# Attention in blocks of two steps, with both maxima in a row and the first pair's preparation split over three engines

## The chip, the cores and the metric

The kernel runs on one core of a Trainium2 chip. The engines are TensorE (PE, with its weight loads as PEld), VectorE (DVE), ScalarE (ACT), GpSimd (POOL) and SyncE (SP), which issues DMAs. The metric is the device time of one launch in microseconds (us). Before the change it is 756.32, the median of three runs.

## The reference

Three stages in one launch. The change touches the first, attention with buckets:

```
q_bits = (q @ proj) > 0 ; k_bits = (k @ proj) > 0      # 6 bits, a bucket number per token
mask   = q_bucket[:, None] == k_bucket[None, :]
scores = where(mask, q @ k.T / 8, -1e9)
attn   = exp(scores - max) / (sum + 1e-9)
out    = attn @ v                                      # 16 heads, 768 tokens, head size 64, fp32
```

The second stage routes each token to one of 8 experts (an argmax, kept or renewed by a gate) and runs two matrix products for it. The third mixes tokens and channels with sine and cosine waves. Inputs are fp32.

## The kernel before

The 16 heads are worked on in 8 pairs. A step g (0 to 95) is one tile of 128 queries of one head: pair g // 12, head a = g % 2 of the pair, tile t = g % 12 // 2 (`place`, L105). Each step has:

- `score` (L363), TensorE: four matmuls into one of two PSUM tiles `scores[g % 2]`, two from q_aug and k_aug (64 rows of high parts and 12 rows of signs, which add a large negative number where the buckets differ), two from q_hl and k_lh (the high and low parts of the split of an fp32 product). It waits until the exponential of step g - 2 has read the tile.
- `maximum` (L272), DVE: the row's maximum by a reduction (L275), a flag `match` (L279) and the bias of the exponential (L281, a scalar_tensor_tensor whose two inputs are both `neg_max`).
- `exponential` (L216), ScalarE: `probs[g % 3]` from the scores, and the row's total.
- `turn` (L381), TensorE: six transposes of probs into the only `turned` tile. It waits for the exponential of its step and for the eviction of the step before (`s_ev`).
- `evict` (L207), ScalarE: `turned` into probs_t in SBUF.
- `products` (L390), TensorE: probs_t times v into pv, for one of six tiles of keys.
Once in six steps pv is copied to SBUF (`evict_out`, L284, DVE), turned back into `side` (`turn_out`, L403, TensorE), and divided by the totals (`normalise`, L298, DVE). Once a pair `reciprocals` (L290).

Nothing plans this: each engine runs a program written out by hand, in order, and semaphores join them. TensorE's loop (L416) has in step g: score(g), turn(g - 2), and, where g is odd, products of two key tiles (8 matmuls). ScalarE's (L225): evict(g - 2), exponential(g). DVE's (L320): maximum(g), and then what n = g % 12 asks for.

While a pair runs, the next one is prepared. GpSimd (L189) starts when the last score of the previous pair is done, and makes for each head q_hl (scaled q, rounded to fp32r, L168), the high part of k in k_aug (L174) and in k_lh (L176), and the low part of k (L183, a subtraction). DVE makes q_aug at n = 1 and 4 (`q_augment`, L252) and the low part of q at n = 3 and 10 (`q_low`, L257). TensorE projects q at n = 5 and k at n = 7 on proj (`project`, L344) into `side`; DVE turns the projections into signs at n = 5, 6 (q of the two heads) and 7, 8 (k) (`signs`, L263). `side_free` (L355) keeps TensorE from overwriting `side` before the signs and the normalising that read it are done: it waits on `s_bits` and `s_norm`.

The first pair is prepared ahead of the loop. SP loads q of head 0, proj, q of head 1; ScalarE's queue loads k of both. ScalarE makes q_hl and the high half of k_lh of both heads (L202). DVE makes for head 0 k_aug, q_aug, the low part of q, the low part of k, then the signs of q and k, and then the same for head 1 without the low part of k, which GpSimd makes (L186). The first score waits for all eight sign instructions (L369).

Behind the last step the loops run on (TURN_LAG 15 steps) until all turns, products and outputs are done; then the routing stage begins.

Of the kernel before, what the change touches and what calls it, by code (L numbers as in the profile page):

```python
# [4 lines left out]
F32 = mybir.dt.float32  # L5
# [4 lines left out]
ALU = mybir.AluOpType  # L10
ACT = mybir.ActivationFunctionType
# [3 lines left out]
B, H, S, D = 2, 8, 768, 64  # L15
# [9 lines left out]
SCALE = 1.0 / 8.0  # L25
# [16 lines left out]
def attention(nc, ctx, qT, kT, v, proj, x_all, ident, zeros, load_routing, clear):  # L42
# [72 lines left out]

    @block.sync
    def _(sp):
        load_rows(sp, q_raw, qT, 0, 0)
        sp.dma_start(proj_raw[:], proj).then_inc(s_const_ld, 16)
        load_rows(sp, q_raw, qT, 0, 1)  # L120

        def load_qk(pair, a):
            load_rows(sp, q_raw, qT, pair, a)
            load_rows(sp, k_raw, kT, pair, a)

        def load_v(pair):
            for a in range(2):
                sp.dma_start(v_in[pair % 2][:, a, :, :],
                             v[2 * pair + a, :, :].rearrange("(t p) d -> p t d", p=P)).then_inc(s_v[pair % 2], 16)

        for a in range(2):
            load_qk(1, a)
        for pair in range(2):
            load_v(pair)
        load_routing(sp)
        sp.wait_ge(s_constp, 3)
        for n in range(2):
            clear(sp, None, n)
        for pair in range(NPAIRS):
            if pair + 2 < NPAIRS:  # L140
                sp.wait_ge(s_z, 2 * pair + 4)
                for a in range(2):
                    h = 2 * pair + a
                    sp.wait_ge(s_qaug, h + 1)
                    sp.wait_ge(s_qlo, h + 1)
                    sp.wait_ge(s_khi, h + 1)
                    sp.wait_ge(s_klo, h + 1)
                    load_qk(pair + 2, a)
            if pair > 0:
                for n in range(2):  # L150
                    clear(sp, pair - 1, n)
            if pair + 2 < NPAIRS:
                sp.wait_ge(s_pv, 2 * pair + 2)
                load_v(pair + 2)

    @block.gpsimd
    def _(pool):
        nc.gpsimd.memset(ident[:], 0.0).then_inc(s_constp, 1)
        pool.wait_ge(s_constp, 1)
        nc.gpsimd.affine_select(out=ident[:], in_=ident[:], compare_op=ALU.not_equal, fill=1.0, base=0,  # L160
                                pattern=[[-1, P]], channel_multiplier=1).then_inc(s_constp, 1)
        nc.gpsimd.memset(zeros[:], 0.0).then_inc(s_constp, 1)

        def q_high(pair, a):
            p = pair % 2
            pool.wait_ge(s_klo, 2 * pair + a)
            pool.wait_ge(s_qk[p][a], 32 * (pair // 2) + 32)
            nc.gpsimd.tensor_scalar(q_hl[p][a][:], q_raw[p][a][:], SCALE, None, ALU.mult).then_inc(s_qhi, 1)  # L168

        def k_high(pair, a):  # L170
            p = pair % 2
            pool.wait_ge(s_qk[p][a], 32 * (pair // 2) + 32)
            pool.wait_ge(s_qhi, 2 * pair + a + 1)
            nc.gpsimd.tensor_copy(k_aug[p][a][0:D, :], k_raw[p][a][0:D, :]).then_inc(s_kaug, 1)  # L174
            pool.wait_ge(s_kaug, 2 * pair + a + 1)
            nc.gpsimd.tensor_copy(k_lh[p][a][D:P, :], k_raw[p][a][D:P, :]).then_inc(s_khi, 1)  # L176

        def k_low(pair, a):
            p = pair % 2
            pool.wait_ge(s_kaug, 2 * pair + a + 1)  # L180
            if pair > 0:
                pool.wait_ge(s_khi, 2 * pair + a + 1)
            nc.gpsimd.tensor_tensor(k_lh[p][a][0:D, :], k_raw[p][a][0:D, :], k_aug[p][a][0:D, :].bitcast(F32),  # L183
                                    ALU.subtract).then_inc(s_klo, 1)

        k_low(0, 1)  # L186
        pool.wait_ge(s_qhi, 2)
        pool.wait_ge(s_khi, 2)
        for pair in range(NPAIRS):  # L189
            if pair + 1 < NPAIRS:  # L190
                if pair > 0:
                    pool.wait_ge(s_sc, 12 * pair)
                for a in range(2):
                    q_high(pair + 1, a)
                    k_high(pair + 1, a)
                    k_low(pair + 1, a)

    @block.scalar
    def _(act):
        for a in range(2):  # L200
            load_rows(act, k_raw, kT, 0, a)
        for a in range(2):  # L202
            act.wait_ge(s_qk[0][a], 32)
            nc.scalar.activation(q_hl[0][a][:], q_raw[0][a][:], ACT.Copy, scale=SCALE).then_inc(s_qhi, 1)
            nc.scalar.copy(k_lh[0][a][D:P, :], k_raw[0][a][D:P, :]).then_inc(s_khi, 1)

        def evict(g):  # L207
            pair, a, t = place(g)
            j = g // 6
            act.wait_ge(s_tp, g + 1)  # L210
            if g % 6 == 0 and j >= 2:
                act.wait_ge(s_pv, j - 1)
            nc.scalar.copy(probs_t[j % 2][:, a, :, t % 3 * P:(t % 3 + 1) * P].rearrange("k (b n) q -> k b n q", b=2),  # L213
                           turned[:, :, 0:HALF].rearrange("k b (n q) -> k b n q", n=3)).then_inc(s_ev, 1)

        def exponential(g):  # L216
            pair, a, t = place(g)
            act.wait_ge(s_max, 2 * g + 2)
            if g >= 3:
                act.wait_ge(s_tp, g - 2)  # L220
            nc.scalar.activation(probs[g % 3][:].rearrange("p (b n) -> p b n", b=2), scores[g % 2][:, :, 0:HALF], ACT.Exp,  # L221
                                 bias=bias[:, pair, a, t:t + 1], scale=match[:, pair, a, t:t + 1],
                                 accum_out=total[:, pair, a, t:t + 1]).then_inc(s_exp, 1)

        for g in range(STEPS + TURN_LAG):  # L225
            if 0 <= g - T_LAG < STEPS:
                evict(g - T_LAG)
            if g < STEPS:
                exponential(g)

    @block.vector
    def _(dve):
# [65 lines left out]
        def normalise(j):  # L298
# [5 lines left out]
                                    recip[:, :, tiles].rearrange("q a t -> q t a").unsqueeze(3).to_broadcast([P, 3, 2, D]),  # L304
                                    ALU.mult).then_inc(s_norm, 1)

        for a in range(2):
            dve.wait_ge(s_qk[0][a], 32)
            nc.vector.tensor_copy(k_aug[0][a][0:D, :], k_raw[0][a][0:D, :]).then_inc(s_kaug, 1)
            q_augment(0, a)  # L310
            q_low(0, a)
            if a == 0:
                dve.wait_ge(s_kaug, 1)
                nc.vector.tensor_tensor(k_lh[0][0][0:D, :], k_raw[0][0][0:D, :], k_aug[0][0][0:D, :].bitcast(F32),
                                        ALU.subtract).then_inc(s_klo, 1)
            for of_k in range(2):
                dve.wait_ge(s_z, 2 * a + of_k + 1)
                signs(0, a, of_k, (side, pv)[of_k])

        for g in range(STEPS + TURN_LAG):  # L320
            pair, n = divmod(g, 12)
            if g >= EVICT_LAG and (g - EVICT_LAG) % 6 == 0 and (g - EVICT_LAG) // 6 < PARTS_OF_PAIRS:
                evict_out((g - EVICT_LAG) // 6)
            if g < STEPS:
                maximum(g)
                if pair + 1 < NPAIRS:
                    if n in (3, 10):
                        q_low(pair + 1, n // 6)
                    if n in (1, 4):
                        if n == 1 and pair > 0:  # L330
                            dve.wait_ge(s_sc, 12 * pair)
                        q_augment(pair + 1, n // 4)
                    if n in (Q_AT, K_AT):
                        dve.wait_ge(s_z, 2 * pair + 4 + n // K_AT + 1)
                    if n in (Q_AT, Q_AT + 1, K_AT, K_AT + 1):
                        signs(pair + 1, (n - Q_AT) % 2, n // K_AT, side)
            if n == 2 and 0 < pair <= NPAIRS:
                reciprocals(pair - 1)
            if g >= TURN_LAG and (g - TURN_LAG) % 6 == 0 and (g - TURN_LAG) // 6 < PARTS_OF_PAIRS:
                normalise((g - TURN_LAG) // 6)  # L340

    @block.tensor
    def _(pe):
# [19 lines left out]
        def score(g):  # L363
# [2 lines left out]
            if g >= 2:  # L366
                pe.wait_ge(s_exp, g - 1)
            if g % 12 < 2:
                pe.wait_ge(s_bits, 8 * pair + 8)  # L369
                pe.wait_ge(s_qlo, 2 * pair + a + 1)  # L370
                pe.wait_ge(s_khi, 2 * pair + a + 1)
                pe.wait_ge(s_klo, 2 * pair + a + 1)
# [42 lines left out]

        for g in range(STEPS + TURN_LAG):  # L416
            pair, n = divmod(g, 12)
            if g < STEPS:
                score(g)
            if 0 <= g - T_LAG < STEPS:  # L420
                turn(g - T_LAG)
            if 0 <= g - PV_LAG < STEPS and g % 2 == 1:
                for m in (g - PV_LAG - 1, g - PV_LAG):
                    products(*divmod(m, 6))
            if pair + 1 < NPAIRS and n in (Q_AT, K_AT):
                side_free(g)
                for a in range(2):
# [982 lines left out]
```

## Time and profile before

| | |
|---|---|
| median of 3 runs | 756.32 us (755.98 to 756.4) |
| the profiled execution's own time | 756.28 us |
| its span | 754.5 us |
| attention, first load to last normalising | 0.8 to 273.6 us of the span |
| TensorE busy | 649.6 us (86%) |
| DVE, ScalarE, GpSimd busy | 441.1, 350.2, 290.3 us |
| mean granted clock of TensorE | 0.937 |

How to read it: the trace is one execution. Times in rows count from the span's start. A row of the timeline gives the start, the duration of what is merged in it, the engine, the source line, the operation, output <- input, the count, and in brackets how long the engine was idle ahead of it and what released it. Busy time is not the same as a bound: matmuls are pipelined and overlap with weight loads, so an engine's next start tells more than its share.

### The profile page before, as it was taken

What the parts mean: (1) busy time and instruction counts of PE and PEld (TensorE: products, weight loads), DVE (VectorE), ACT (ScalarE), POOL (GpSimd) and SP (SyncE); (2) the same over time, 40 slices, a digit from 0 to 9 for tenths busy, and PEclk for the clock granted to TensorE, in tenths of its full rate; (3) what the DMA queues carried; (4) which work ended last, traced back from release to release, by engine and by line L of the source; (5) the groups of instructions that cost most, each with busy time, mean ns of one, the idle gap of its engine ahead of it and who ended that gap; (6) DMA issues with size and microseconds to landing.
All of it is one profiled execution on the core that took longest, in us unless ns stands there. A gap on an engine that the chain in (4) does not pass through costs nothing. (4 is left out here: it accounts for less than half of the span.)

```text
span 754.5 us, 10408 instructions
## 1 busy us (share of the span) xinstructions
PE 649.6 (86%) x3742; PEld 513.0 (68%) x3743; DVE 441.1 (58%) x736; ACT 350.2 (46%) x528; POOL 290.3 (38%) x163
## 2 busy tenths in 40 slices
PE   2899999999999979207999999999477899799998
PEld 0666666666666659107889998899365678678886
DVE  6788888888886421703466545561368885632222
ACT  2677676776767723004245543451245554622100
POOL 3360632605420026252366444660255655733300
PEclk9999999999999995557999999999888999989999
DMA  9103261541615035244676566711442102122311
GB/s 297 53 1 120 97 217 25 193 145 73 217 57 189 1 149 214 83 172 164 223 252 217 201 212 232 250 45 42 142 173 77 56 1 84 42 84 84 111 43 56
DMA packets 50975, 96.09 MB, mean 127 GB/s; under 512 B 16624, under 2 KB 16624, under 8 KB 50928
## 3 DMA queue, kind: packets, MB, share of 16 engines
q1 hardware_dynamic: 48720, 88.38, 34.4%
q0 software_dynamic: 1920, 6.29, 2.4%
q10 hardware_dynamic: 288, 0.79, 0.3%
q8 instruction: 30, 0.49, 0.3%
q14 instruction: 17, 0.14, 0.1%
HBM read 69.23 MB, written 26.21 MB: 127 GB/s over the span
## 5 line engine op out<-in xcount | busy, mean ns | idle before, releaser
L835 POOL TENSOR_TENSOR w_lo<-stage,w_hi 128x1024 fp32r<-128x1024 f32 x28 | 85.2, 3064 | 86.7 <-ACT w_hi L830 86.7
L221 ACT ACTIVATE probs<-scores,bias,match 128x768 f32<-128x768 f32 x96 | 95.5, 994 | 43.6 <-DVE bias L281 43.6
L275 DVE TENSOR_REDUCE neg_max<-scores 128x1 f32<-128x768 f32 x96 | 91.2, 950 | 22.4 <-PE scores L377 19.8
L213 ACT COPY probs_t<-turned 128x768 f32<-128x768 f32 x96 | 76.5, 797 | 39.2 <-PE turned L386 38.0
L386 PE MATMUL turned<-ident,probs 128*128 128x128 f32 x576 | 81.2, 278 | 9.7 <-ACT probs_t L213 9.6
L386 PEld LDWEIGHTS turned<-ident,probs 128*128 128x128 f32 x576 | 66.0, 142 | 24.8 <-issue 23.0
L924 PE MATMUL up<-xt_hi,w_hi 128*128 128x256 f32 x256 | 73.4, 287 | 3.6 <-DVE xt_lo L877 2.0
L168 POOL TENSOR_SCALAR q_hl<-q_raw 128x768 fp32r<-128x768 f32 x14 | 33.5, 2394 | 111.0 <-PE scores L377 110.1
L924 PE MATMUL up<-xt_hi,w_lo 128*128 128x256 f32 x256 | 73.1, 286 | 0.0
L924 PE MATMUL up<-xt_lo,w_hi 128*128 128x256 f32 x256 | 73.1, 286 | 0.0
L398 PE MATMUL pv<-probs_t,v_in 128*64 128x384 f32 x384 | 72.3, 498 | 0.8 <-DVE out_t L288 0.8
L377 PE MATMUL scores<-k_aug,q_aug 76*128 76x384 f32 x192 | 60.1, 395 | 11.6 <-DVE k_aug L268 9.0
L1262 PE MATMUL y<-z_hi,wt_hi 128*128 128x512 f32 x144 | 58.1, 403 | 8.7 <-POOL wt_lo L1046 5.9
L835 DVE TENSOR_TENSOR w_lo<-stage,w_hi 128x1024 fp32r<-128x1024 f32 x28 | 54.3, 1940 | 6.0 <-ACT w_hi L830 5.3
L1262 PE MATMUL y<-z_lo,wt_hi 128*128 128x512 f32 x144 | 57.3, 398 | 0.0
L1262 PE MATMUL y<-z_hi,wt_lo 128*128 128x512 f32 x144 | 57.0, 396 | 0.0
L830 ACT CAST w_hi<-stage 128x1024 fp32r<-128x1024 f32 x56 | 55.7, 1046 | 0.0
L377 PEld LDWEIGHTS scores<-k_aug,q_aug 76*128 76x128 f32 x192 | 30.0, 196 | 36.1 <-issue 18.5
L863 ACT ACTIVATE ht_hi<-up 128x512 fp32r<-128x512 f32 x32 | 19.2, 600 | 73.6 <-PE up L924 73.6
L1052 POOL TENSOR_TENSOR z<-z,x_tok 128x512 f32<-128x512 f32 x24 | 35.4, 1496 | 46.5 <-ACT z L1108 46.5
L924 PEld LDWEIGHTS up<-xt_hi,w_hi 128*128 128x128 f32 x256 | 49.9, 195 | 2.7 <-DVE xt_lo L877 2.4
L1046 POOL TENSOR_TENSOR wt_lo<-wt_raw,wt_hi 128x1536 fp32r<-128x1536 f32 x11 | 39.4, 3584 | 31.6 <-ACT wt_hi L1076 31.6
(161 smaller groups left out, 1377.5 us busy)
## 6 DMA issues: line engine op xcount, KB each, us to landing
stage<-in_w SPq DMA_DIRECT2D x64, 512.0 KB, 4.8
wt_raw<-in_w_tok SPq DMA_DIRECT2D x12, 768.0 KB, 4.4
x_slots<-zeros SPq DMA_DIRECT2D x7, 1024.0 KB, 8.9
y_slots<-zeros SPq DMA_DIRECT2D x7, 1024.0 KB, 11.2
q_raw<-in_qT SPq DMA_DIRECT2D x16, 384.0 KB, 5.3
k_raw<-in_kT SPq DMA_DIRECT2D x14, 384.0 KB, 6.0
x_in<-x_slots SPq DMA_DIRECT2D x10, 512.0 KB, 5.0
y_slots<-y_out SPq DMA_DIRECT2D x8, 512.0 KB, 2.8
```

What stands on the lines that cost most here:

```text
L213: nc.scalar.copy(probs_t[j % 2][:, a, :, t % 3 * P:(t % 3 + 1) * P].rearrange("k (b n) q -> k b n q", b=2), turned[:, :, 0:HALF].rearrange ...
L221: nc.scalar.activation(probs[g % 3][:].rearrange("p (b n) -> p b n", b=2), scores[g % 2][:, :, 0:HALF], ACT.Exp, bias=bias[:, pair, a, t:t ...
L275: nc.vector.tensor_reduce(neg_max[:, pair, a, t:t + 1], scores[g % 2][:, :, 0:HALF], AX.XY, ALU.max, negate=True).then_inc(s_neg, 1)
L377: last = nc.tensor.matmul(scores[g % 2][:, half, 0:HALF], qq[:, rows], kk[:, half * HALF:half * HALF + HALF], start=n == 0, stop=n == 1)
L386: last = nc.tensor.transpose(turned[:, k // 3, k % 3 * P:(k % 3 + 1) * P], probs[g % 3][:, k * P:(k + 1) * P], ident[:])
L398: last = nc.tensor.matmul(pv[a * D:(a + 1) * D, 0:HALF], v_in[pair % 2][:, a, k, :], probs_t[j % 2][:, a, k, :], start=k == 0, stop=k == T ...
L830: nc.scalar.copy(w_hi[w][:, r, :], stage[:, r, :]).then_inc(s_wh, 1)
L835: name.tensor_tensor(w_lo[w][:, r, :], stage[:, r, :], w_hi[w][:, r, :].bitcast(F32), ALU.subtract).then_inc(done, 1)
L924: last = nc.tensor.matmul(up[f // 2][:, f % 2, :], (w_hi, w_lo)[b][w][:, k, f * P:(f + 1) * P], (xt_hi, xt_lo)[a][:, k, :], start=k == 0 a ...
L1046: nc.gpsimd.tensor_tensor(wt_lo[i % 3][:], wt_raw[:], wt_hi[i % 3][:].bitcast(F32), ALU.subtract).then_inc(s_wtl, 1)
L1052: nc.gpsimd.tensor_tensor(z[m][c % 2][:], z[m][c % 2][:], x_tok[:, c, :], ALU.mult).then_inc(s_z, 1)
L1262: last = nc.tensor.matmul(y[n % 4][:], (wt_hi, wt_lo)[a][n % 3][:, m, s, :], (z_hi, z_lo)[w][:, c, m, :], start=s == 0 and m == 1 and k == ...
```

## The change

Four edits: SP loads proj ahead of both q's. The first pair's preparation goes over three engines: DVE makes k_aug and q_aug of head 0 only and the low parts of q, ScalarE makes k_aug and q_aug of head 1 behind its four instructions, GpSimd makes the low part of k of both heads; the first score waits for the signs of its own head only. TensorE's loop has, in an even step, turn(g - 2), score(g), score(g + 1), and in an odd step turn(g - 2) and the products. DVE computes the maxima of g and g + 1 one behind the other in the even step, ahead of what else both steps ask for. ScalarE's loop is as before.

```diff
     def _(sp):
-        load_rows(sp, q_raw, qT, 0, 0)
         sp.dma_start(proj_raw[:], proj).then_inc(s_const_ld, 16)
-        load_rows(sp, q_raw, qT, 0, 1)
+        for a in range(2):
+            load_rows(sp, q_raw, qT, 0, a)
...
             if pair > 0:
                 pool.wait_ge(s_khi, 2 * pair + a + 1)
+            elif a == 1:
+                pool.wait_ge(s_klo, 1)
...
-        k_low(0, 1)
+        for a in range(2):
+            k_low(0, a)
...
+        act.wait_ge(s_kaug, 1)
+        nc.scalar.copy(k_aug[0][1][0:D, :], k_raw[0][1][0:D, :]).then_inc(s_kaug, 1)
+        act.wait_ge(s_qaug, 1)
+        nc.scalar.activation(q_aug[0][1][0:D, :], q_raw[0][1][0:D, :], ACT.Copy, scale=SCALE).then_inc(s_qaug, 1)
...
+        dve.wait_ge(s_qk[0][0], 32)
+        nc.vector.tensor_copy(k_aug[0][0][0:D, :], k_raw[0][0][0:D, :]).then_inc(s_kaug, 1)
+        q_augment(0, 0)
         for a in range(2):
-            dve.wait_ge(s_qk[0][a], 32)
-            nc.vector.tensor_copy(k_aug[0][a][0:D, :], k_raw[0][a][0:D, :]).then_inc(s_kaug, 1)
-            q_augment(0, a)
             q_low(0, a)
-            if a == 0:
-                dve.wait_ge(s_kaug, 1)
-                nc.vector.tensor_tensor(k_lh[0][0][0:D, :], k_raw[0][0][0:D, :], k_aug[0][0][0:D, :].bitcast(F32),
-                                        ALU.subtract).then_inc(s_klo, 1)
...
             if g < STEPS:
-                maximum(g)
+                if g % 2 == 0:
+                    maximum(g)
+                    maximum(g + 1)
...
             if g % 12 < 2:
-                pe.wait_ge(s_bits, 8 * pair + 8)
+                pe.wait_ge(s_bits, 8 * pair + (8 if pair > 0 else 4 * a + 4))
...
-            if g < STEPS:
-                score(g)
-            if 0 <= g - T_LAG < STEPS:
-                turn(g - T_LAG)
-            if 0 <= g - PV_LAG < STEPS and g % 2 == 1:
+            if g % 2 == 0:
+                if 0 <= g - T_LAG < STEPS:
+                    turn(g - T_LAG)
+                for m in (g, g + 1):
+                    if m < STEPS:
+                        score(m)
+            else:
+                if 0 <= g - T_LAG < STEPS:
+                    turn(g - T_LAG)
                 for m in (g - PV_LAG - 1, g - PV_LAG):
-                    products(*divmod(m, 6))
+                    if 0 <= m < STEPS:
+                        products(*divmod(m, 6))
```

## Rows read from the trace of the kernel before

**Rows 1.** Table by stretches: engines' busy time, granted clock (1.00 is 2.4 GHz), DMA.

```profile
core 0: us, PE busy (x) PEld busy (x) DVE busy (x) ACT busy (x) POOL busy (x), PEclk, DMA share, GB/s
...
60.00:120.00 60.00, 57.46 (x370) 37.44 (x366) 51.00 (x104) 42.26 (x72) 23.45 (x16) 1.00 0.41 137
264.00:274.00 10.00, 7.57 (x45) 3.42 (x46) 2.63 (x7) 0.80 (x1) 0.10 (x2) 1.00 0.00 0
```

**Rows 2.** Timeline, one block of the attention loop (start, duration, engine, line, operation).

```profile
168.89 0.96 DVE L275 TENSOR_REDUCE neg_max<-scores 128x1 f32<-128x768 f32 x1
...
170.14 0.99 ACT L221 ACTIVATE probs<-scores,bias,match 128x768 f32<-128x768 f32 x1 [0.19 <-DVE bias L281]
170.48 0.30 PEld L377 LDWEIGHTS scores<-k_aug,q_aug 76*128 76x128 f32 x2 [0.60 <-issue]
...
171.12 0.75 PEld L386 LDWEIGHTS turned<-ident,probs 128*128 128x128 f32 x6
...
171.49 0.96 DVE L275 TENSOR_REDUCE neg_max<-scores 128x1 f32<-128x768 f32 x1 [1.39 <-PE scores L377]
171.84 0.30 PEld L377 LDWEIGHTS scores<-k_aug,q_aug 76*128 76x128 f32 x2
...
172.14 0.80 ACT L213 COPY probs_t<-turned 128x768 f32<-128x768 f32 x1 [0.93 <-PE turned L386]
...
173.06 0.64 PEld L386 LDWEIGHTS turned<-ident,probs 128*128 128x128 f32 x6 [0.56 <-issue]
...
173.87 0.20 PEld L398 LDWEIGHTS pv<-probs_t,v_in 128*64 128x64 f32 x4 [0.17 <-issue]
...
175.31 0.30 PEld L377 LDWEIGHTS scores<-k_aug,q_aug 76*128 76x128 f32 x2 [0.60 <-issue]
```

**Rows 3.** Timeline, projection, signs and turned output of a pair.

```profile
154.19 0.12 PEld L350 LDWEIGHTS side<-q_raw,w_bits 64*12 64x12 f32 x8 [0.60 <-issue]
...
154.95 0.30 PEld L377 LDWEIGHTS scores<-k_aug,q_aug 76*128 76x128 f32 x2 [0.64 <-issue]
...
155.09 1.25 DVE L268 TENSOR_SCALAR q_aug<-side,thresh_q 12x384 fp32r<-12x384 f32 x2 [0.91 <-PE side L350]
...
165.37 0.31 PEld L406 LDWEIGHTS side<-ident,out_t 128*128 128x128 f32 x3 [0.60 <-DVE k_aug L268]
```

**Rows 4.** Timeline, GpSimd's preparation of a pair beside DVE's bias.

```profile
75.28 2.43 POOL L168 TENSOR_SCALAR q_hl<-q_raw 128x768 fp32r<-128x768 f32 x1 [18.57 <-PE scores L377]
...
76.81 0.15 DVE L281 SCALAR_TENSOR_TENSOR bias<-neg_max 128x1 f32<-128x1 f32 x1
...
79.70 1.81 POOL L183 TENSOR_TENSOR k_lh<-k_raw,k_aug 64x768 fp32r<-64x768 f32 x1
...
85.98 1.81 POOL L183 TENSOR_TENSOR k_lh<-k_raw,k_aug 64x768 fp32r<-64x768 f32 x1 [0.15 <-POOL k_lh L176]
...
86.22 1.58 DVE L281 SCALAR_TENSOR_TENSOR bias<-neg_max 128x1 f32<-128x1 f32 x1
```

**Rows 5.** Timeline, the start of the kernel and the end of the loop.

```profile
1.22 0.43 SPq L119 DMA_DIRECT2D proj_raw<-in_proj  x1
...
5.20 0.84 ACT L204 ACTIVATE q_hl<-q_raw 128x768 fp32r<-128x768 f32 x1 [2.20 <-DMA q_raw<-in_qT]
...
5.93 0.55 DVE L309 CAST k_aug<-k_raw 64x768 fp32r<-64x768 f32 x1
...
6.98 0.96 DVE L260 SCALAR_TENSOR_TENSOR q_hl<-q_raw,q_hl 64x768 fp32r<-64x768 f32 x1
...
12.56 2.45 DVE L260 SCALAR_TENSOR_TENSOR q_hl<-q_raw,q_hl 64x768 fp32r<-64x768 f32 x1
...
17.67 0.50 PEld L377 LDWEIGHTS scores<-k_aug,q_aug 76*128 76x128 f32 x2 [10.31 <-DVE k_aug L268]
...
23.14 1.40 PEld L386 LDWEIGHTS turned<-ident,probs 128*128 128x128 f32 x6
...
28.45 0.64 PEld L386 LDWEIGHTS turned<-ident,probs 128*128 128x128 f32 x6 [0.24 <-issue]
...
262.10 0.64 PEld L386 LDWEIGHTS turned<-ident,probs 128*128 128x128 f32 x6 [0.60 <-issue]
```

## The prediction

> I write n for a step (0 to 95), and S(n), M(n), X(n), E(n), T(n) for its scores, maximum with bias, exponential, eviction of the turned probabilities and turn; a block is two steps, a pair six blocks, B0 to B5. All times are us.
>
> **What bounds the kernel now.** I read the table by stretches first, then the timeline of one block, then the timelines of the pair's preparation and of the start. The table shows the attention loop with TensorE 57.5 of 60 busy at granted clock 1.00 [rows 1], so a change of the loop's order is worth what it does to TensorE's next start, not to DVE's or ScalarE's totals. The block in the timeline [rows 2] is 170.48 to 175.31, 4.83 long: S, T, S, T, then eight products. TensorE's only stall in it is the 0.56 ahead of the second turn: it waits for E of the turn before it, because there is one `turned` tile. Work alone would be S 0.64, T 0.72, S 0.64, T 0.81 and products 1.44 = 4.25 (start to start of the weight loads; the first S from 170.48 to 171.12, the turns from 171.12 and 173.06). DVE and ScalarE hang beside this: X(n) starts when it can and T(n) comes a block later, so their delays cost nothing. The preparation of the next pair shows that: there the bias lasts up to 1.58 [rows 4], where it takes 0.15 elsewhere, and the loop doesn't slow. Projections add 0.76 each to a block [rows 3].
>
> **The loop after the change.** TensorE's order in a block becomes T(2b-2), S(2b), S(2b+1), T(2b-1), products. ScalarE's order stays E(2b-2), X(2b), E(2b-1), X(2b+1). T(2b) waits for E(2b-1), E(2b-1) stands behind X(2b) in ScalarE's order, X(2b) needs M(2b), M(2b) needs S(2b), and S(2b) stands behind T(2b-2). That is a closed chain through four engines, once per block. Its links: T to S 0.72 (0.64 of loads at least, 0.81 when the turn starts from a stop); S to reduction 1.01 (170.48 to 171.49); reduction to X 1.25 (168.89 to 170.14); X to E 0.99, its length; E to next turn 0.92 (172.14 to 173.06) [rows 2]. Sum 4.89, with 4.81 and 4.98 as ends. So the stall moves, it doesn't go: 4.89 for 4.83. What is gained is that the projections and turned outputs fit into the new idle time: TensorE's work ends at 4.2 after the block's start, so one with a projection lasts 4.2 + 0.76 = 4.96 instead of 5.59, and one with the turned output (0.28 in each half of a pair) 4.89.
>
> What is lost is that the signs and DVE's biases now stand on the path.
>
> Signs: within a block (0 = its first turn) M(2b) starts at 0.72 + 1.01 = 1.73, M(2b+1) 1.24 later at 2.97, and DVE is free at 4.21. Everything else of both steps comes behind. In B2 the q projection is made at 4.2, signs follow 0.90 later and last 1.25 [rows 3]: DVE is free at 6.35, the next maximum is due at 4.96 + 1.73 = 6.69, nothing lost. In B3 the second head's q signs run from 4.21 to 5.46, and the k projection waits for them, as it overwrites `side`: 5.51 + 0.76 gives a block of 6.27. Before, these signs lay between the two maxima and were done in time. In B4 the last k signs start behind evict_out (0.56), k signs of the first head and two maxima, some 0.23 late: 4.44 to 5.69, and the turned output waits for them too (it has such a wait already, 0.60 at most, at 165.37 [rows 3]): 5.74 + 0.28 = 6.02.
>
> Locks: each bias (two SBUF inputs) that starts while GpSimd casts or subtracts ends 0.01 to 0.04 behind the end of that instruction; 86.22 + 1.58 = 87.80 against 85.98 + 1.81 = 87.79 is one of 26 [rows 4]. Before, this was covered. Now M(2b)'s bias is in the chain. GpSimd starts a pair's preparation when the last score of the pair before is there: with t the start of B5, t + 1.36 + 1.0 = t + 2.4. From its start the two subtractions end at 6.23 and 12.51 [rows 4]; DVE's q_low of B5 (t + 4.21 to 5.16) holds the cast up by another 0.15. So they end at t + 8.78 and t + 15.06. B0's first bias would come at t + 4.89 + 2.79 = t + 7.7, in the first subtraction: X at t + 8.8, then 0.99 and 0.92, B1 starts at t + 10.7. Its first bias would come at t + 13.5, in the second: X at t + 15.1, B2 starts at t + 17.0, 2.3 later than three free blocks. Whatever the small terms, the ends of these subtractions fix it.
>
> The Trainium skill, SBUF — State Buffer, section on what contends for the shared port pair, says that the pair is locked for the whole instruction by whichever starts first, of a DVE instruction with two SBUF inputs and a GpSimd instruction that reads SBUF. The rows agree for casts and subtractions, but not for GpSimd's scaling of q: 76.81's bias took 0.15 inside 75.28 + 2.43 [rows 4], as did all seven that fell there. I go by the rows; the rule is a rival below.
>
> A pair so costs 17.0 + 4.96 + 6.27 + 6.02 = 34.25 from B5 to B5. Before to compare: T(2) to T(94) is 28.45 to 262.10, 233.65 [rows 5]. After: rest of the first pair 4.96 + 6.27 + 6.02 = 17.25; six pairs 205.5; then seven blocks with no preparation, 34.2. Sum 257.0: 23.3 more. Behind T(94) the order is as before.
>
> **The first pair.** DVE used to do both heads' preparation one after the other and TensorE's first score waited for all of it, 17.67 [rows 5]. Now: loads are there from 5.20, when ScalarE starts on them; putting proj's load ahead delays q by one issue slot, 0.43 (0 to 0.45 as k's comes by ScalarE's queue), and brings proj early, so k_aug starts at 5.65, not 5.93, and q_aug, as long (0.55), ends at 6.75. GpSimd subtracts 6.25 to 8.1; q_low is a two-input instruction and will wait for it, as one did at 12.56 for 2.45, so both q_lows are done at 10.0 (8.7 if not held, each 0.96). ScalarE's four instructions become six; none is longer than its 0.80 eviction by much, so it ends near 10.7, before it is asked for. Four sign instructions 2.5: S(0) at 12.55; four more: S(1) at 15.05; M(0) there too, as DVE does it behind all signs. X(0) 16.55 with GpSimd's cast in front of the bias, T(0) 17.7, and with the durations of a cold TensorE (1.40 for a turn's six loads at 23.14 against 0.64 later [rows 5]) S(2) at 19.1, M(2) 20.8 (1.01 stretched in the same proportion as a turn), X(2) 22, E(1) 23, T(2) at 24.2 with half of one more lock. Before 28.45: 4.2 gained, between 3.5 and 5.5. Against it, TensorE's long durations are gone only at 28.45, after a stretch of dense work; the new order has gaps until products begin, so at least B2 runs with the long ones: 0.6 on its turn and 0.7 on its scores, 1.3 more (0 to 5).
>
> Waits of SP for scores, high and low parts and its clearing stores move with the loop; a pair's loads are issued a whole pair ahead of their use. The edits that split preparation over three engines have no cost later.
>
> **Sum.** The profiled execution took 756.28 (span 754.5; the median of the runs is 756.32, 0.04 off). 756.3 + 23.3 - 4.2 + 1.3 = 776.7.
>
> **Rivals.**
> 1. The locks don't hit the first maximum (GpSimd's phase is off, or DVE's instructions delay it more): for, of some 30 us of a pair only 6.9 are locked (four casts and two subtractions), so a bias can fall beside; against, B0 and B1 both lie across it in my times. Six pairs 2.3 cheaper: 763.
> 2. Faster than before. The signs are over when TensorE asks for them and no lock counts, because TensorE itself comes later in each block, and the hidden projections and turned outputs win. It decides where DVE is free before 4.2 - 1.25 of a block; I find 4.21. Then the 46 blocks from T(2) to T(94) cost 46 x 4.89 and 0.07 more in each of seven with a projection, 225.4, against 233.65: 756.3 - 8.2 - 4.2 + 1.3 = 745.
> 3. TensorE falls to the lower clock in the loop. For: 20% of idle time now, in gaps up to 1.5, and the routing stage behind attention does drop. Against: at the loop's end TensorE had gaps and 7.57 of 10 busy, at granted clock 1.00 [rows 1], with turns of 0.64 [rows 5]. A cold block is TensorE-bound, about 8 for 4.25 of work; a third of the 46 blocks gives some 50 more: 825, and ten blocks 808.
> 4. The scaling of q locks too, as the skill's rule has it. As a mechanism: B5's first bias, at t + 2.8, would wait to t + 4.9, B0's to t + 11.3, and B1's then falls behind the second subtraction; B2 starts at t + 18.3, 1.3 more per pair: 784.
>
> **Chances.** Forecast (own range 769 to 784) 0.66; locks beside 0.12; faster 0.07; clock 0.07; scaling locks 0.05; something about equal in gain and loss 0.03. The clock of the routing stage behind can shift by a few us either way with where its idle time lies. 80% range 759 to 787. Of differences above 0.2% (what a measurement can tell): faster 0.08, same 0.03, slower 0.89.
>
> **What would show it.** In the loop, TensorE's stall in a block stands ahead of the first turn, behind E of the turn before; the block in a pair without preparation is 4.9; the last pair shows it clean. Blocks of one pair go near 4.9, 5.8, 6.3, 5.0, 6.3, 6.0 (B5, B0, B1 to B4). DVE's first bias of B0 and B1 is long. The k projection and the following turned output are released by DVE's signs, over 1 us late. First score at 12.6, T(2) near 24. I am wrong if E(2b-1) is not what releases T(2b), if the last pair's block is below 4.6, or if TensorE's matmuls take double time in the loop.

## The result, and the profile after

The changed kernel takes 771.12 us (median, 769.49 to 771.95) beside 756.15 of the kernel before: ratio 1.0196, 95% interval 1.0181 to 1.0211, 15.0 us slower. The forecast was 776.7, range 759 to 787. The profiled execution took 769.49, span 767.7.

The loss lies in attention. Its last instruction is followed by the routing stage's first one on GpSimd at 273.90 before and 288.67 after: 14.8 later. The two profiled executions differ by 13.2 in all, so the stages behind attention took 1.6 less in that one. By the starts of even turns, T(2) came at 24.21 for 28.45, 4.2 earlier, and T(2) to T(94) took 252.7 for 233.65, 19.0 more.

The table by stretches, as in [rows 1]: TensorE's busy time in the loop falls from 57.5 to 50.3 of 60, its granted clock stays 1.00.

```profile
60.00:120.00 60.00, 50.31 (x340) 34.72 (x337) 45.62 (x95) 38.42 (x66) 21.04 (x15) 1.00 0.41 137
...
264.00:274.00 10.00, 9.61 (x64) 7.13 (x63) 5.91 (x15) 7.42 (x13) 0.00 (x0) 1.00 0.01 2
```

The timeline of the changed kernel, one block of the last pair, where nothing is prepared (start, duration, engine, line, operation). It answers to [rows 2].

```profile
251.21 0.99 ACT L228 ACTIVATE probs<-scores,bias,match 128x768 f32<-128x768 f32 x1 [1.16 <-DVE bias L288]
...
252.19 0.79 ACT L220 COPY probs_t<-turned 128x768 f32<-128x768 f32 x1
...
252.87 1.00 ACT L228 ACTIVATE probs<-scores,bias,match 128x768 f32<-128x768 f32 x1
253.09 0.64 PEld L391 LDWEIGHTS turned<-ident,probs 128*128 128x128 f32 x6 [1.04 <-ACT probs L228]
253.12 0.84 PE L391 MATMUL turned<-ident,probs 128*128 128x128 f32 x6 [0.40 <-ACT probs_t L220]
...
253.69 0.30 PEld L382 LDWEIGHTS scores<-k_aug,q_aug 76*128 76x128 f32 x2
...
254.34 0.36 PEld L382 LDWEIGHTS scores<-k_aug,q_aug 76*128 76x128 f32 x2
...
254.71 0.96 DVE L282 TENSOR_REDUCE neg_max<-scores 128x1 f32<-128x768 f32 x1 [1.39 <-PE scores L382]
...
255.04 0.75 PEld L391 LDWEIGHTS turned<-ident,probs 128*128 128x128 f32 x6
...
255.84 0.95 DVE L282 TENSOR_REDUCE neg_max<-scores 128x1 f32<-128x768 f32 x1
255.96 0.20 PEld L403 LDWEIGHTS pv<-probs_t,v_in 128*64 128x64 f32 x4 [0.17 <-issue]
255.96 0.99 ACT L228 ACTIVATE probs<-scores,bias,match 128x768 f32<-128x768 f32 x1 [1.16 <-DVE bias L288]
...
256.94 0.79 ACT L220 COPY probs_t<-turned 128x768 f32<-128x768 f32 x1
...
257.84 0.64 PEld L391 LDWEIGHTS turned<-ident,probs 128*128 128x128 f32 x6
```

The reader can walk the closed chain through it: turn 253.09, scores 253.69 (0.60), reduction 254.71 (1.02), exponential 255.96 (1.25), eviction 256.94 (0.98), next turn 257.84 (0.90). Sum 4.75. What releases the turn is the eviction: it ends at 252.19 + 0.79 = 252.98, 0.11 ahead of the turn, and the row of the matmuls names it (253.12, `<-ACT probs_t`). The row of the loads names an exponential, but the one that this turn needs had ended at 251.21 + 0.99 = 252.20, and the one that starts at 252.87 is of a later step. The second score (254.34), the second turn (255.04) and the products (255.96) lie beside it, and TensorE's stop has moved from ahead of the second turn to ahead of the first. 4.75 to 4.76 is the length of all six blocks of this pair; before, such a block took 4.83, and 5.10 where it held the turned output, which no longer shows in the length.

The list of waits over attention (what waited, for whom: us in total, times, longest) has the turn's waits at its top (its first row names the exponential for the loads, as above; the row of PE names the eviction), and the second cause, DVE's signs, which the projection and the turned output of `side` wait for:

```profile
PEld turned L391 <- ACT probs L228: 45.2, 35, 2.0
...
PE turned L391 <- ACT probs_t L220: 25.4, 27, 1.3
...
PEld side L355 <- DVE q_aug L275: 12.2, 7, 2.6
PEld side L411 <- DVE k_aug L275: 11.2, 6, 1.9
```

The block lengths, each the distance of two even turns' starts in the timelines, as they stand in the pairs in the middle (a free block is one of the last pair, where nothing is prepared); the kernels below 'after' are the experiments, told further down. A pair is the sum from B5 of the pair before to B4.

| kernel | B5 | B0 | B1 | B2 | B3 | B4 | pair | free block | T(2) | attention's end |
|---|---|---|---|---|---|---|---|---|---|---|
| before | 4.83 | 4.83 | 5.10 | 5.59 | 5.59 | 5.10 | 31.04 | 4.83 | 28.45 | 273.90 |
| after | 5.19 | 5.67 | 6.09 | 5.08 | 6.08 | 5.86 | 33.96 | 4.76 | 24.21 | 288.67 |
| start_only | 4.83 | 4.83 | 5.11 | 5.59 | 5.58 | 5.10 | 31.04 | 4.83 | 23.87 | 270.69 |
| loop_only | 5.19 | 5.67 | 6.09 | 5.08 | 6.08 | 5.86 | 33.97 | 4.76 | 28.78 | 295.47 |
| signs_between | 4.80 | 5.93 | 6.08 | 5.08 | 5.08 | 5.21 | 32.18 | 4.76 | 24.78 | 277.73 |
| bias_one_input | 4.98 | 4.94 | 4.94 | 5.13 | 6.43 | 6.22 | 32.64 | 4.94 | 24.42 | 283.93 |
| bias_min | 4.80 | 4.75 | 4.75 | 5.15 | 6.06 | 5.84 | 31.35 | 4.75 | 23.89 | 274.09 |
| evict_first | 4.86 | 5.23 | 4.82 | 5.08 | 6.08 | 5.86 | 31.93 | 4.83 | 25.17 | 282.32 |
| signs_and_min | 4.80 | 4.75 | 4.75 | 5.62 | 5.08 | 5.20 | 30.20 | 4.75 | 23.78 | 264.87 |
| all_three | 5.53 | 4.82 | 4.82 | 5.09 | 5.09 | 4.96 | 30.31 | 4.83 | 25.57 | 270.48 |
| recip_early | 4.80 | 4.75 | 4.75 | 5.15 | 5.08 | 5.20 | 29.73 | 4.75 | 23.84 | 262.07 |

GpSimd beside DVE's bias, the timeline of B5, B0 and B1 in the changed kernel. It answers to [rows 4].

```profile
76.13 2.13 POOL L168 TENSOR_SCALAR q_hl<-q_raw 128x768 fp32r<-128x768 f32 x1 [21.37 <-PE scores L382]
...
76.44 0.53 DVE L288 SCALAR_TENSOR_TENSOR bias<-neg_max 128x1 f32<-128x1 f32 x1
...
80.81 1.81 POOL L185 TENSOR_TENSOR k_lh<-k_raw,k_aug 64x768 fp32r<-64x768 f32 x1 [0.15 <-POOL k_lh L176]
...
81.57 1.07 DVE L288 SCALAR_TENSOR_TENSOR bias<-neg_max 128x1 f32<-128x1 f32 x1
...
86.90 1.81 POOL L185 TENSOR_TENSOR k_lh<-k_raw,k_aug 64x768 fp32r<-64x768 f32 x1 [0.15 <-POOL k_lh L176]
...
87.25 1.48 DVE L288 SCALAR_TENSOR_TENSOR bias<-neg_max 128x1 f32<-128x1 f32 x1
```

81.57 + 1.07 = 82.64 against 80.81 + 1.81 = 82.62, and 87.25 + 1.48 = 88.73 against 88.71: the bias of B0's and of B1's first maximum ends with GpSimd's subtraction, where it would otherwise have taken 0.15. Before, such waits were there too and nobody waited for them; here the exponential does.

The signs of B3 and B4, the timeline answering to [rows 3]: the projection starts 0.06 behind the end of the signs (99.72 + 1.27 = 100.99, then 101.05), the turned output 0.05 behind (107.34, then 107.39).

```profile
99.72 1.27 DVE L275 TENSOR_SCALAR q_aug<-side,thresh_q 12x384 fp32r<-12x384 f32 x2
...
101.05 0.12 PEld L355 LDWEIGHTS side<-k_raw,w_bits 64*12 64x12 f32 x8 [1.59 <-DVE q_aug L275]
...
101.81 0.64 PEld L391 LDWEIGHTS turned<-ident,probs 128*128 128x128 f32 x6 [0.64 <-ACT probs L228]
...
106.07 1.27 DVE L275 TENSOR_SCALAR k_aug<-side,thresh_k 12x384 fp32r<-12x384 f32 x2
...
107.39 0.31 PEld L411 LDWEIGHTS side<-ident,out_t 128*128 128x128 f32 x3 [1.86 <-DVE k_aug L275]
```

And the start, answering to [rows 5]:

```profile
5.79 0.55 DVE L315 CAST k_aug<-k_raw 64x768 fp32r<-64x768 f32 x1 [2.15 <-DMA q_raw<-in_qT]
...
6.43 2.05 POOL L185 TENSOR_TENSOR k_lh<-k_raw,k_aug 64x768 fp32r<-64x768 f32 x1 [4.45 <-DVE k_aug L315]
...
6.84 2.46 DVE L267 SCALAR_TENSOR_TENSOR q_hl<-q_raw,q_hl 64x768 fp32r<-64x768 f32 x1
...
11.92 0.50 PEld L382 LDWEIGHTS scores<-k_aug,q_aug 76*128 76x128 f32 x2 [4.32 <-DVE k_aug L275]
...
15.52 0.50 PEld L382 LDWEIGHTS scores<-k_aug,q_aug 76*128 76x128 f32 x2 [2.46 <-DVE k_aug L275]
...
17.88 1.14 PEld L391 LDWEIGHTS turned<-ident,probs 128*128 128x128 f32 x6 [1.22 <-ACT probs L228]
...
24.21 0.65 PEld L391 LDWEIGHTS turned<-ident,probs 128*128 128x128 f32 x6 [1.35 <-ACT probs L228]
```

Scores of step 0 begin at 11.92 instead of 17.67, of step 1 at 15.52. DVE's q_low takes 2.46: it lasts 0.82 beyond the end of GpSimd's subtraction (6.43 + 2.05 = 8.48, 6.84 + 2.46 = 9.30).

### The profile page after: what moved, and what is told of

Same layout as the page of the kernel before. It is cut to its first block and busy times, and to the rows that moved or that the text cites. A ratio compares the mean times of both kernels' runs of the same rounds, so it can differ in the third digit from the quotient of the medians.

```text
span 767.7 us, 10409 instructions
## 1 busy us (share of the span) xinstructions
PE 641.7 (84%) x3742; PEld 517.8 (67%) x3743; DVE 438.6 (57%) x733; ACT 348.6 (45%) x530; POOL 292.7 (38%) x164
## 5 line engine op out<-in xcount | busy, mean ns | idle before, releaser
L391 PE MATMUL turned<-ident,probs 128*128 128x128 f32 x576 | 81.4, 278 | 26.1 <-ACT probs_t L220 25.4
L168 POOL TENSOR_SCALAR q_hl<-q_raw 128x768 fp32r<-128x768 f32 x14 | 31.0, 2214 | 125.1 <-PE scores L382 124.2
L382 PE MATMUL scores<-k_aug,q_aug 76*128 76x384 f32 x192 | 55.1, 369 | 4.9 <-DVE k_aug L275 4.9
L382 PE MATMUL scores<-k_lh,q_hl 128*128 128x384 f32 x192 | 50.9, 347 | 0.0
## 6 DMA issues: line engine op xcount, KB each, us to landing
y_slots<-zeros SPq DMA_DIRECT2D x7, 1024.0 KB, 10.5
```

Of the source, the lines that this page charges most:

```text
L382: last = nc.tensor.matmul(scores[g % 2][:, half, 0:HALF], qq[:, rows], kk[:, half * HALF:half * HALF + HALF], start=n == 0, stop=n == 1)
L391: last = nc.tensor.transpose(turned[:, k // 3, k % 3 * P:(k % 3 + 1) * P], probs[g % 3][:, k * P:(k + 1) * P], ident[:])
```

## The experiments

**The two parts by themselves.** Each kernel is the changed one with the other part undone.

```diff
 start_only: the changed kernel with the loops of before
-                if g % 2 == 0:
-                    maximum(g)
-                    maximum(g + 1)
+                maximum(g)
... TensorE: score(g), turn(g - T_LAG), products where g is odd
 loop_only: the kernel before with TensorE's and DVE's loops of the changed one
```

> The first pair's new preparation alone, with the loops of the kernel before. Theory (the loop is slowed by a closed chain from turn to scores, maximum, exponential, eviction and next turn, the start is a gain of its own): the first turn of step 2 comes some 4.2 us earlier and the loop's blocks keep their 4.83 us, so 756.15 - 4.2 = 752. Rival (the start's gain needs the new loop order, or TensorE's later change to short durations eats it): 755 to 756.

Measured 752.56 (ratio 0.9949, 0.9932 to 0.9967). All blocks are those of before, and attention ends 3.2 earlier (273.90 to 270.69). The start is a gain of its own. Of the 4.6 by which T(2) comes earlier, 1.5 is lost again up to T(8): 15.1 from T(2), where the kernel before takes 13.6.

> The new order of TensorE's and DVE's loops alone, with the first pair prepared as before. Theory: from turn 2 to turn 94 252.7 us as in the changed kernel against 233.65, so 756.15 + 19 = 775, and the two parts add up to the change. Rival (the loop is slow only because of how the early start meets GpSimd's work): the loop takes about as long as before, 756 to 760.

Measured 778.52 (1.0300, 1.0282 to 1.0318), 3.5 above the expectation. The pair is 33.97 as in the changed kernel: the early start has no part in the loop's loss. The two parts don't add up to the last us, though: 1.0300 x 0.9949 = 1.0248 for 1.0196. The difference lies in the first pair: T(2) to T(8) takes 17.8 here and 15.6 in the changed kernel, 2.2 more, which with the 1.5 of start_only is 3.7 of the 3.9 that 1.0248 and 1.0196 are apart. TensorE has long durations again here (six loads of a turn in 1.40 at 31.51 and 1.14 at 40.61, where the changed kernel has 0.64 to 0.75 from 24.21 on), and its granted clock is 0.51 in 29.75 to 33.2 and 0.50 in 40.0 to 43.4, the level of 1.2 GHz; in the changed kernel it stays at 1.00 there.

**The signs.** The second head's signs go between the two maxima.

```diff
                 if g % 2 == 0:
                     maximum(g)
+                    if pair + 1 < NPAIRS and n in (Q_AT + 1, K_AT + 1):
+                        signs(pair + 1, 1, n // K_AT, side)
                     maximum(g + 1)
...
-                    if n in (Q_AT, Q_AT + 1, K_AT, K_AT + 1):
-                        signs(pair + 1, (n - Q_AT) % 2, n // K_AT, side)
+                    if n in (Q_AT, K_AT):
+                        signs(pair + 1, 0, n // K_AT, side)
```

> The changed kernel, with the second head's sign instructions (of q in block 3, of k in block 4) between the two maxima of the block instead of behind both. Theory (TensorE's projection and its turned output wait for these signs): block 3 falls from 6.08 to 4.96, block 4 from 5.86 to 4.8, 2.2 us in each of six pairs and 1.1 in the first, 14.3 in all: 771.1 becomes 757. Rival (DVE is what is full, and the second maximum, 1.25 us later, stalls the exponential and the scores of the next block instead): less than half of it, 764 to 771.

Measured 760.46, 10.7 less than the changed kernel; in the trace attention ends 10.9 earlier. B3 falls to 5.08 and B4 to 5.21, so the signs were what held them. The timeline of B3 here: signs at 96.44 to 97.71, before TensorE's products are over; the projection at 97.89, the turn right behind it.

```profile
96.44 1.27 DVE L275 TENSOR_SCALAR q_aug<-side,thresh_q 12x384 fp32r<-12x384 f32 x2
...
97.89 0.12 PEld L357 LDWEIGHTS side<-k_raw,w_bits 64*12 64x12 f32 x8 [0.60 <-DVE q_aug L275]
...
98.65 0.64 PEld L393 LDWEIGHTS turned<-ident,probs 128*128 128x128 f32 x6 [0.64 <-issue]
```

3.5 less was gained than expected. B4 keeps 0.45: its first reduction starts at 100.75 where 98.65 + 1.62 = 100.27 was due, behind the first head's k signs and evict_out. And B5 with B0 hardly shrink: 10.73 for 10.86, as B0's bias ends with GpSimd's subtraction whenever it starts.

**The locks.** First with a bias of one tensor input that reads `match`:

```diff
-            nc.vector.scalar_tensor_tensor(bias[...], neg_max[...], -FLOOR, neg_max[...], ALU.is_le, ALU.mult)
+            dve.wait_ge(s_max, 2 * g + 1)
+            nc.vector.tensor_scalar(bias[...], neg_max[...], match[...], None, ALU.mult)
...
```

> The changed kernel, with the bias made by a tensor_scalar of neg_max with match as its per-partition scalar (one tensor input) instead of an instruction with two SBUF tensor inputs; it must wait for match. Theory (a two-input DVE instruction waits for the end of GpSimd's casts and subtractions): the long biases go, blocks 5, 0 and 1 fall from 5.19, 5.67 and 6.09 to 4.8, 14.8 us over six pairs, and the added wait costs some 0.07 in each of 48 blocks, 3.4: 771.1 becomes 759.5. Rival (any DVE instruction on small operands beside GpSimd waits, or the wait is for something else): the biases stay long and the time is 771 to 775.

Measured 767.81, 8 above the expectation. The locks are gone, B5, B0 and B1 fall to 4.98, 4.94, 4.94; the timeline has the bias at 0.21 inside a subtraction:

```profile
81.35 1.81 POOL L185 TENSOR_TENSOR k_lh<-k_raw,k_aug 64x768 fp32r<-64x768 f32 x1 [0.15 <-POOL k_lh L176]
...
82.07 0.21 DVE L289 TENSOR_SCALAR bias<-neg_max,match 128x1 f32<-128x1 f32 x1
```

But waiting for `match` makes the maximum longer by 0.18, and the free block goes from 4.76 to 4.94, by 0.18: the maximum stands in the chain. I had set 0.07. Where two maxima and the signs stand in a row it costs twice, 0.35 in B3 and in B4.

Then without the wait:

```diff
-            nc.vector.scalar_tensor_tensor(bias[...], neg_max[...], -FLOOR, neg_max[...], ALU.is_le, ALU.mult)
+            nc.vector.tensor_scalar(bias[...], neg_max[...], 16.0, None, ALU.min)
...
```

> The changed kernel, with the bias made from neg_max alone by one tensor_scalar (the smaller of it and 16), so it has one tensor input and no wait for match; a row without a matching key gets another constant bias, which its division takes out again. Theory (the closed chain, with GpSimd's locks on its biases; the one-input form with a wait cost 0.18 us a block more and gained the locks back): no long bias, free blocks stay 4.76, blocks 5, 0 and 1 fall from 5.19, 5.67 and 6.09 to 4.8, 15.5 less some 0.4 in the projecting block, where the scores come as they did: 771.1 becomes 756. Rival (the locks' time is taken up elsewhere, as DVE's other instructions then collide with GpSimd): 762 to 768.

Measured 755.10 (0.9992, 0.9979 to 1.0005): 16.0 less than the changed kernel, level with the kernel before. B5, B0 and B1 are free blocks. Undoing GpSimd's locks on the bias so gives back 16 us of the changed kernel, undoing the signs' place 11. No run separates whether the old bias waited for its second input or for its kind of instruction: both new ones are a tensor_scalar.

**Which link holds the turn.** Both evictions of a block ahead of both exponentials:

```diff
-            if 0 <= g - T_LAG < STEPS:
-                evict(g - T_LAG)
+            if g % 2 == 0:
+                for m in (g - T_LAG, g - T_LAG + 1):
+                    if 0 <= m < STEPS:
+                        evict(m)
```

> The changed kernel, with ScalarE evicting both turns of a block ahead of both exponentials, instead of one eviction ahead of each. Theory: in a free block nothing changes, for the next turn needs the eviction and the exponential both, and eviction (end of the second turn at 2.87, plus 0.78) and then exponential (0.99, plus 0.13) is 4.77 after the block's start, as exponential and then eviction is; but a late bias is then hidden up to 0.78, so blocks 5, 0 and 1 lose 0.4, 0.8 and 0.8: six times 2.0, 771.1 becomes 759. Rival (the eviction standing behind the exponential is what stalls TensorE, as the wait's name in the trace says): the free block falls to some 4.2, and the time below 750.

Measured 761.92, 3 above the expectation. The free block is 4.83, not 4.2: the rival that the eviction's place in ScalarE's queue alone is the stall falls. The run doesn't take the eviction out of the chain, though; it closes another chain of nearly the same length, as the expectation had it. In this timeline of a free block the second turn (loads at 258.01) is evicted from 259.04, the exponential follows at 259.74, and the turn 1.13 behind its start, at 260.87:

```profile
259.04 0.80 ACT L220 COPY probs_t<-turned 128x768 f32<-128x768 f32 x1 [1.28 <-PE turned L393]
...
259.74 1.00 ACT L228 ACTIVATE probs<-scores,bias,match 128x768 f32<-128x768 f32 x1
...
260.87 0.64 PEld L393 LDWEIGHTS turned<-ident,probs 128*128 128x128 f32 x6 [1.10 <-ACT probs L228]
```

B0 and B1 lose 0.4 and 1.3, as a late bias hides behind the eviction. The first pair takes 5.2 more than in the changed kernel from T(0) to T(8) (27.2 for 21.9), where TensorE has its long durations again; the granted clock is 0.51 in 26.5 to 30 and 0.50 in 36.8 to 43.6:

```profile
27.60 1.40 PEld L393 LDWEIGHTS turned<-ident,probs 128*128 128x128 f32 x6
...
37.89 1.14 PEld L393 LDWEIGHTS turned<-ident,probs 128*128 128x128 f32 x6 [1.17 <-ACT probs L228]
```

**Products left out.** Key tiles 1 and 3 of six, in either kernel:

```diff
+            if k in (1, 3):
+                return
```

> The changed kernel, leaving out the products of two of six key tiles (1 and 3 of each part), four matmuls of 0.72 us in two of three blocks. Theory (the block is a chain in which products don't stand): free blocks stay 4.76, only the block with the q projection loses 0.3 where its products are short: 769 to 771. Rival (TensorE is what is full): two thirds of 47 blocks lose 0.72, 748 to 750.

> The kernel before with the same products left out. Theory (there the block is TensorE's own work plus its wait for one eviction, with the products in it): blocks with short products lose 0.6 to 0.72, about 30 of them, 756 becomes 735 to 738. Rival (the same chain through ScalarE bounds both kernels): 753 to 756.

Measured 798.84 and 764.14. The output of attention decides where tokens are routed, so the later stages had other work; the whole times say nothing, only attention does (that it is the routing which made the launches longer was not tried by itself). In the kernel before, B5 falls from 4.83 to 4.44, B1 from 5.10 to 4.46 and the last pair's B2 from 4.82 to 4.18, and attention ends at 256.58, 17.3 earlier, where 18 to 21 was expected. In the changed kernel the free blocks stay 4.76 and attention ends at 290.95, 2.3 later. So products bound the one and not the other. The block with the q projection loses its 0.3, as expected, in four of six pairs (4.76 for 5.08). What makes attention longer are four blocks of 6.0, 6.0, 6.7 and 6.0 that were 4.8, 5.1, 5.2 and 5.1, 4.6 more together. The first lies in the first pair's long durations; in the other three the granted clock falls, at 58.4, 109.6 and 229.0. The table by stretches has in one of them

```profile
104.00:108.00 4.00, 3.60 (x24) 2.72 (x23) 3.87 (x9) 1.80 (x4) 0.00 (x0) 1.00 1.03 266
108.00:112.00 4.00, 2.56 (x12) 2.56 (x13) 1.88 (x5) 2.17 (x5) 0.00 (x0) 0.70 0.92 328
```

(the second row) a granted clock of 0.70; it is 0.50, the level of 1.2 GHz, in 109.6 to 113.0. Each of the three falls comes directly behind a stop of TensorE of 1.84 to 1.87 (here 107.60 to 109.44), but most stops of that length in this run are followed by none (73.97, 142.84 and others), so the stop alone doesn't decide it. With less to do TensorE did fall to its lower level inside the loop, which my third rival had; in the changed kernel the clock stays at 1.00 from 24 to the end of attention.

**Both remedies, and more.**

> The changed kernel with both remedies: the second head's signs between the two maxima, and the bias from neg_max alone. Theory (signs and locks are separate additions to the same chain): blocks 5, 0 to 4 of a pair take 4.8, 4.75, 4.75, 5.15, 5.1, 5.2, 29.75 for 33.95, six times 4.2 less, and 0.9 in the first pair: 771.1 - 26 = 745, ahead of both kernels and of the start's change alone (752.6). Rival (with one cause gone the other takes its time, so that they don't add): 750 to 753.

Measured 747.29 (0.9885, 0.9868 to 0.9901). The causes add up but for 0.47 in each B2, 5.62 for 5.15. The timeline shows the lock at another instruction, DVE's addition ahead of the reciprocal, 128x12 with one input, usually 0.16 long: 51.98 + 1.64 = 53.62 against 51.78 + 1.80 = 53.58.

```profile
51.78 1.80 POOL L185 TENSOR_TENSOR k_lh<-k_raw,k_aug 64x768 fp32r<-64x768 f32 x1
...
51.98 1.64 DVE L301 TENSOR_SCALAR recip<-total 128x12 f32<-128x12 f32 x1
```

> The same with both evictions of a block ahead of both exponentials. Theory: the free block is 4.82 as in the run with that order alone (4.76 without it), 0.06 in some 30 blocks, a late second maximum is hidden in block 4 (0.3 in each of six), and the first pair costs up to 5 more where TensorE keeps its long durations in it, as that order did: 745 to 750, no gain over the one before it. Rival (what the order hides of DVE's delays counts more): 742 or less.

Measured 750.61 (0.9931, 0.9908 to 0.9953), slower than without that order of evictions: the two first blocks of the loop take 7.26 and 7.25 for 5.98 and 4.98, with long durations, and B5 takes 0.7 more and B4 0.2 less. The trace shows where in B5: its second scores start at 74.74 behind 0.76 of waiting for the exponential that frees their tile, which starts at 73.60, because the maximum ahead of it starts at 72.36, behind the second head's k signs.

> The kernel with both remedies (747.3), with the reciprocals of the pair before one step earlier, n = 1 instead of 2. In that kernel DVE's addition ahead of the reciprocal (128x12, one SBUF input) lasted 1.64 instead of 0.16, up to the end of GpSimd's subtraction, and block 2 took 5.62. Theory (the lock has only moved from the bias to this instruction, which has one input but more than one element): one step earlier it lies beside GpSimd's scaling of q, block 2 falls to 5.15, and 747.3 - 6 x 0.47 = 744.5. Rival (block 2 is late because of something else, the projection of q or the low part of q): block 2 stays at 5.6 and the time at 747.

```diff
-            if n == 2 and 0 < pair <= NPAIRS:
+            if n == 1 and 0 < pair <= NPAIRS:
```

Measured 745.04 (0.9857, 0.9840 to 0.9873), with B2 at 5.15. The addition waits there too, 0.78 for 0.16 in all six pairs, but nothing in the chain waits for it. It is the fastest of the kernels run: 10.5 below the kernel before (755.58 beside it) and 26.1 below the changed one, with the changed one's order of TensorE.

## Why the prediction was right, and by what it was off

The direction and the mechanism held, and the median is 5.6 below the 776.7: 15.0 us lost, 20.4 forecast. Step by step:

- *The closed chain, 4.89.* Right; measured 4.76. The link from turn to scores is 0.60 (253.09 to 253.69), shorter than both 0.72 and the lower end 0.64: the chain's turn starts from a stop, and there the scores' loads follow sooner, where I had taken 0.81 as that case. Seven free blocks: 33.3 for 34.2.
- *Signs hold B3 and B4, 6.27 and 6.02.* Right; 6.08 and 5.86. Two maxima in a row are 1.13 apart (254.71 to 255.84), not the 1.24 that I took, so DVE is free 0.2 sooner. Undoing it gained 10.7.
- *Locks fix B5 to B1 at 17.0.* 5.19 + 5.67 + 6.09 = 16.95. B0's and B1's biases ended where they should. B5 had a lock that I had none for (below), and the free part was shorter, but neither moves the total, as GpSimd's two subtractions fix it: they end at 8.92 and 15.01 behind B5's start for 8.78 and 15.06. signs_between shows the same, with a shorter B5, a longer B0 and the same B1. Undoing it gained 16.0.
- *Projection hidden, 4.96.* 5.08; TensorE's products and projection end a little later than summed.
- *Six pairs, 205.5.* 203.7.
- *Rest of the first pair, 17.25.* 15.6 (4.77, 6.08, 4.76). The step that failed: I gave its B4 a turned output, but the first one is made at step 15, so that block is 4.76 and not 6.02, which is 1.26 of the 1.65. The q projection's block is short because no products stand in it yet.
- *The start, T(2) at 24.2.* 24.21, with X(0), T(0), S(2), M(2) and X(2) each within 0.2 of the time given; S(0) at 11.92 for 12.55 and S(1) at 15.52 for 15.05, since DVE makes head 0's signs ahead of head 1's low part, which I had the other way round.
- *Long durations in B2, 1.3.* None in the changed kernel. They ended at 24.2, before B2; the reason given, gaps ahead of the products, did not hold here. They came in other runs with the same order of TensorE, 2.2 in loop_only and some 5 in evict_first, with the granted clock at its lower level there, so the value was a guess.

The misses sum: 0.9 + 1.8 + 1.65 + 1.3 = 5.65 of 20.4, which leaves 14.75; the trace has 14.77 at the end of attention. All four lie on the same side, so the total did not come out by misses that cancel.

Of the rivals, the locks missing the first maximum and the gain are refuted by the rows above, and the lower clock by the granted clock of 1.00 in the loop. The scaling of q does lock, but not for its whole length, see below; with the waits that the fourth rival gave it, B2 would start 1.3 later than it does.

The Trainium skill's page SBUF — State Buffer, section Who interferes with whom, says that whoever issues first gets the shared port pair for the whole instruction, and that a copy or tensor_scalar can want it too, in its two-port modes. The rows agree for the two-input biases beside casts and subtractions and for the 128x12 addition beside subtractions; whether that addition ran in such a mode no run here shows. A tensor_scalar on 128x1 (the new biases, 0.14 to 0.21) never waited. The scaling of q differs from the rule: it held a bias off until 0.84 behind its start, of its 2.13.

## What to carry to other kernels

Before reordering an engine's program, write down the closed chain through all engines that the new order makes, link by link from start to start in the timeline; that sum, not the engine's work, is the period, and what was covered slack (a lock, an instruction behind two others) is on the path from then on. A wait's name is only the last link: giving the eviction, which seemed to be held up, the first place in its queue moved the free block by 0.07 us, and upwards, as the exponential then came last. Where a reorder loses, look which small instructions stand in the new chain before giving it up; a move of two sign instructions, a move of the reciprocals and a one-input bias turned 15 us of loss into 10.5 of gain.

## What the runs showed of the hardware that was not expected

- GpSimd's scaling of q (tensor_scalar 128x768, 2.13 us) holds off a two-input DVE bias in its first part only: in all six pairs with a bias starting 0.3 into it, the bias ended 0.83 to 0.84 behind the scaling's start (76.13 against 76.44 + 0.53), while those that began 0.9 us or more into it took 0.15. In the kernel before every bias fell into the later part. The 128x12 addition, which has one input, started 0.25 into the scaling in recip_early and lasted 0.78, to 1.03 or 1.04 behind the scaling's start, in all six pairs.
- TensorE's first long durations end, in these runs, about where the trace's records of its clock begin. In the changed kernel the first record, at full clock, starts at 23.44, in the kernel before at 28.10, in all_three at 31.24, and the first short turn starts at 24.21, 28.45 and 32.82. Ahead of the first record the table by stretches prints 1.00, though the turns take 1.40 and 1.14 us there; that is the lack of a record and not a clock that was read.
- Where long durations come back later in the first pair, the clock is recorded at 0.5, 1.2 GHz (as in 12.68 to 26.33 of loop_only, whose records begin earlier than the others', and whose turns at 21.93 and 25.52 take 1.15 and 1.14): 29.75 to 33.16 and 39.99 to 43.40 in loop_only, 26.53 to 29.94 and 36.77 to 43.59 in evict_first, once each at 36.16 in bias_one_input and at 34.95 in bias_min. TensorE stopped for 2.36 (37.21 to 39.57) ahead of the second fall in loop_only and for 2.37 (31.92 to 34.29) in the changed kernel, which has no fall. What decides it was not settled; it moves a kernel's time by up to some 5 us.
